# Attention, two mixture-of-experts layers: no zero products between the attention steps from the second step on

### What is the reference?

```python
def _attn_ref(q, k, v):                       # batch 8, heads 8, seq 576, head_dim 64
    Sp = S // 8
    k_p = k.reshape(B, H, Sp, 8, D).mean(axis=3)      # keys and values pooled by 8: 72 each
    v_p = v.reshape(B, H, Sp, 8, D).mean(axis=3)
    scores = scale * np.matmul(q, k_p.transpose(0, 1, 3, 2))
    attn = softmax(scores)                            # over 72
    return np.matmul(attn, v_p)

def reference(...):
    x = attn_out.transpose(0, 2, 1, 3).reshape(4608, 512)
    x = _moe_ref(x, ...)       # 8 experts, 512 -> 1024 -> 512, top 2 of noisy gates
    return _moe2_ref(x, ...)   # 8 experts, top 1
```

### What was edited?

The two groups of zero products are left out of every step in which `i` is 0 or more. Since both stand under `if tile(i + 1)`, only step i = -1 keeps them: 35 steps lose four zero products each, 140 in all. The waits around them stay. The zero products of the steps before i = -1, and those of the other stages, stay too.

```diff
@@ -1079,7 +1079,8 @@
                 if tile(i + 1):
                     pe.wait_ge(prob_ready, i + 2 + PRIMED)
                     pe.wait_ge(pT_ready, i + 1 + PRIMED)
-                    keep_warm(2, psT[:, 0, :])
+                    if i < 0:
+                        keep_warm(2, psT[:, 0, :])
                     for n, u, hd in units(i + 1):
                         t = pe.transpose(psT[0:SP, u // 4, u % 4 * P:(u % 4 + 1) * P],
                                          prob[:, (i + 1) % 2, n * SP:(n + 1) * SP], ident[:])
@@ -1130,7 +1131,8 @@
                 if tile(i + 1):
                     pe.wait_ge(xa_ready, i + 1 + PRIMED)
                     pe.wait_ge(lgh_done, i + 1 + PRIMED)
-                    keep_warm(2, psO[:, 0, :])
+                    if i < 0:
+                        keep_warm(2, psO[:, 0, :])
                     pe.wait_ge(pT_ready, i + 2 + PRIMED)
                     pair = (i + 1) // J
                     if (i + 1) % J == 0:
```

### Where does the old version spend its time?

One profiled execution on the slowest core, in us unless ns is written; L12 is line 12 of the kernel. 1 busy time (PEld: TensorE's weight loads), 2 busy tenths in 40 slices (PEclk: granted clock), 3 DMA queues, 4 the chain that ended last, 5 costly groups with the idle time before them and its releaser, 6 DMA issues.

```text
span 1910.5 us, 40519 instructions
## 1 busy us (share of the span) xinstructions
PE 1832.1 (96%) x11629; PEld 1494.1 (78%) x11630; DVE 543.4 (28%) x1178; ACT 495.1 (26%) x886; POOL 855.6 (45%) x842
## 2 busy tenths in 40 slices
PE   6999779999999999999999999988899999999997
PEld 4777558888888888888888888866788887788886
DVE  3566672222222222222222222202322222222221
ACT  2455342222222222222222222222222222222221
POOL 1547057263552733616337273151277638717210
PEclk8999889999999999999999999998799999999999
DMA  7886704243342432424325242154034323413100
GB/s 221 232 258 196 261 17 120 40 109 65 78 98 40 110 61 56 109 40 104 71 45 126 42 104 61 21 172 132 24 118 122 103 70 117 129 41 104 41 28 7
DMA packets 95436, 185.90 MB, mean 97 GB/s; under 512 B 22732, under 2 KB 24780, under 8 KB 95376
## 3 DMA queue, kind: packets, MB, share of 16 engines
q1 hardware_dynamic: 59760, 106.34, 18.7%
q0 software_dynamic: 24672, 58.75, 15.3%
q10 hardware_dynamic: 10944, 19.99, 3.1%
HBM read 138.23 MB, written 52.30 MB: 100 GB/s over the span
## 4 chain that ended last, share of the span: by engine, by line
PE 88%; DVE 3%; DMA 3%; issue 2%; SPq 1%; POOL 1%; ACT 1%; ACTq 0%; POOLq 0%; DVEq 0%
PE psQ L1199 12%; PE psQ L1201 12%; PE psS L1201 12%; PE psQ L1200 12%; PE psS L1200 12%; PE psS L1199 12%; PE psT L1228 5%; PE psX L1190 3%; PE psO L1140 2%; PE psT L1084 1%; DMA x2t<-x 1%; PE psS L1098 1%; PE psS L1169 1%; PE psT L1038 1%; PE psQ L1115 1%
## 5 line engine op out<-in xcount | busy, mean ns | idle before, releaser
L1199 PE MATMUL psQ<-W,hh 128*128 x976 | 394.0, 404 | 4.9 <-DVE hl L940 3.7
L1199 PE MATMUL psS<-W,xh 128*128 x976 | 392.0, 402 | 6.6 <-DVE xl L921 5.8
L1201 PE MATMUL psS<-W,xl 128*128 x976 | 384.0, 393 | 0.0
L1200 PE MATMUL psS<-W,xh 128*128 x976 | 383.2, 393 | 0.0
L1201 PE MATMUL psQ<-W,hl 128*128 x976 | 383.2, 393 | 0.0
L1200 PE MATMUL psQ<-W,hh 128*128 x976 | 381.5, 391 | 0.0
L523 POOL DMA_INDIRECT x<-y,scol x79 | 126.0, 1595 | 513.6 <-issue 260.6
L940 DVE TENSOR_TENSOR hl<-psT,hh 128x512 fp32r<-128x512 f32 x244 | 157.2, 686 | 631.7 <-ACT hh L702 631.7
L465 POOL TENSOR_TENSOR W<-raw,W 128x512 f32 x256 | 326.7, 1286 | 0.0
L688 ACT ACTIVATE y<-psQ,w_all 128x512 f32<-128x512 f32 x122 | 83.9, 688 | 619.6 <-PE psQ L1201 619.6
L1199 PEld LDWEIGHTS psS<-W,xh 128*128 128x128 f32 x976 | 184.6, 189 | 43.8 <-issue 8.1
(11 more groups left out here) (176 smaller groups left out, 1740.7 us busy)
## 6 DMA issues: line engine op xcount, KB each, us to landing
raw<-in_moe_w_dram SPq DMA_DIRECT2D x256, 256.0 KB, 2.6
ring<-in_k_dram SPq DMA_DIRECT2D x12, 768.0 KB, 7.4
ring<-in_v_dram SPq DMA_DIRECT2D x12, 768.0 KB, 11.4
x<-zeros SPq DMA_DIRECT2D x36, 256.0 KB, 2.9
x2t<-x ACTq DMA_DIRECT2D x18, 512.0 KB, 5.2
x<-xa ACTq DMA_DIRECT2D x16, 512.0 KB, 4.3
qb<-in_q_dram SPq DMA_DIRECT2D x6, 1024.0 KB, 18.7
xg<-x,gcol POOLq DMA_INDIRECT x122, 4.2
```

The source lines that it names most:

```text
L1199: pe.matmul(o, a, hi, start=(c == 0), stop=False)
L1200: pe.matmul(o, a, lo, start=False, stop=False)
L1201: last = pe.matmul(o, b_, hi, start=False, stop=(c == count - 1))
```

### What were the times without the change?

| | |
|---|---|
| time, median of 3 runs | 1902.51 us (1902.27 to 1902.6) |
| the profiled execution's own time | 1912.17 us |
| its span | 1910.5 us |
| TensorE matmul busy | 1832.1 us (96%) |
| VectorE, ScalarE, GpSimd busy | 543.4, 495.1, 855.6 us |
| mean granted TensorE clock over the span | 0.975 of full speed |
| moved by DMA | 185.90 MB |

### What did the forecast say?

TensorE was taken to bound attention; of 28 us from 35 steps, 7.5 us up to the values' landing plus 8.8 us behind it gave about 16 us, taken as 15.5 to the end: 1887 us, range 1876 to 1907.

### Did it help?

The kernel now needs 0.66% less time.

| | before | after |
|---|---|---|
| time, median of 8 runs each | 1902.55 us (1901.09 to 1910.18) | 1894.11 us (1884.63 to 1896.94) |
| ratio | | 0.9934, 95% interval 0.9915 to 0.9952 |
| span of the profiled execution | 1910.5 us | 1892.5 us |
| last `den` of attention starts at | 217.19 us | 207.58 us |
| mean granted TensorE clock | 0.975 | 0.971 |

The change makes the kernel faster: the whole interval of the ratio lies under 1. The medians are 8.4 us apart; the ratio comes to 12.6 us (1902.55 x 0.0066). Two of the eight runs of before took over 1909 us, which its median leaves aside. In the two profiles attention ends 9.6 us earlier (217.19 - 207.58), and that is where the gain lies.

The account below looks back on a forecast made before the run.

Parts of the forecast that it names:

- the sum for attention: Attention: 7.5 us up to the landing of the pooled values plus 8.8 us behind it, about 16 us gained.
- What a step gains: Each of 35 attention steps: psT pair 0.44 us, psO pair 0.4 us, about 0.8 us a step, 28 us.
- data that come at their own time: Attention: pooled values come by loads and GpSimd sums TensorE doesn't pace, issued 38 to 41 us apart; steps will wait.
- The sum's first term: Attention up to step 24: only some 7.5 us gained, from near 169.5 us to the landing; the rest spent waiting.
- the landing: Attention, step 24: the last pooled values, their way back issued at 157.5 us, arrive at 162 us.
- The sum's second term: Attention, the 11 steps behind step 24: each gains 0.8 us, 8.8 us.
- The way to the other side: Most of attention: TensorE's clock falls, steps stretch by about a fifth, time about 1912 us; chance 0.18 slower.

### Why was the prediction right, and where its terms were off?

The prediction was 1887 us, 15.5 us under before, with a range of 1876 to 1907. Measured were 1894.11 us, 8.4 us under before by the medians and 12.6 us by the ratio. The direction and the mechanism held; the sum for attention, 16.3 us, was too large (9.6 us in the profiles), and the time still lies inside because the range was wide.

**What a step gains: right.** A step is one tile of attention; two pairs of zero products were taken out of it, one ahead of the psT transposes and one ahead of the psO products. The prediction took 0.8 us a step: 0.44 us by which the psT pair delayed the transposes, and 0.4 us for the psO pair. Measured were 0.84 us: the step went from 4.38 to 3.54 us, and with keys from 4.70 to 3.86. TensorE remained the engine that sets the pace. With the psT pair alone taken out the step took 3.97 us, so each pair is worth about 0.4 us.

**That much of it would be lost again to data that come at their own time: right, and together with the transfers that bring them this is the main cause of the measured outcome.** The prediction had 28 us shrink to 16; measured, 35 steps times 0.84 us are 29.4 us, and attention became 9.9 us shorter in the profiles. The pooled values of the next of the four pairs of batches come through loads, GpSimd's sums and a way through DRAM at times of their own, and TensorE runs up to them and waits. With the loads of the values left out of both kernels, the change was worth 17.9 us by the ratios and 19.6 us by the medians (1899.44 to 1879.87 us), where it is worth 12.6 and 8.4 us with them. These loads took the wait away and a quarter of attention's transfers with it, so that run alone does not name the wait; two traces do. With zero products kept for three more steps TensorE came 4.1 us sooner to tile 24, and its wait for the last pair's values grew from 3.54 to 5.63 us, though they landed 2.0 us earlier. (In the profile after, this wait and the half clock behind it make 6.2 us of the 19.5 that are missing from 29.4.) In another kernel, the same up to tile 25, the clock rose sooner, and TensorE waited 4.17 us for the second pair's values, where the change had no wait. With the zero products ahead of the psO products put back the ratio was 0.9942, against 0.9934; this fits, but it proves little, since half of the gain (0.9967) lies within its interval (0.9916 to 0.9968) and the values came some 6 us earlier in its profile.

**The sum's first term, 7.5 us up to the landing: too large.** The prediction placed the landing at 162 us, from an issue at 157.5 us in the trace of before. In the profile after the issue came at 162.04 us and TensorE went on at 165.09, so 5.0 us had been gained (170.08 before). Half of the 4.5 us by which the issue was late came up while the values were written to DRAM (4.38 us and not 2.10). Nothing in the profiles ties the chain to TensorE, but it varies: in three profiles of kernels that differ from the change only in where zero products stand, the last issue came at 155.8, 159.4 and 159.9 us. One landing read from one trace was taken as fixed.

**The sum's second term, 11 steps of 0.8 us behind the landing: too large.** The clock was at half behind the wait (0.59 in 165 to 170 us), so the psO products there took 2.20 us and not 1.36. And the last three steps of attention, which have no new scores to make, gained 0.33 us each (3.87 to 3.54). Against 8.8 us predicted, 4.6 were gained behind the landing (9.6 - 5.0): 1.3 us were lost in the two steps at half clock, and 5.9 gained from tile 26 to the end.

**The way to the other side, a lower clock over most of attention: it did not come like that.** The prediction gave a slower kernel, by a clock that falls for want of work, a chance of 0.18. The clock was at half in three places, at the start until after 60 us and behind pauses of 2.6 and 3.5 us, and these three places, pauses included, miss 5.1, 6.4 and 6.2 us of what the steps should have gained; between them it stayed at 1.00 with no zero product in the stream, for instance in 65 to 100 us. The late rise at the start does not follow from the missing zero products alone: in 50 to 55 us the clock was 0.50 after the change and 1.00 in a kernel with the same program up to there. In the middle it fell only behind pauses, and not behind every one: behind those of 1.59, 1.93 and 1.02 us it stayed at 1.00, but behind one of 1.69 us in the kernel with zero products in three more steps it fell (0.66 in 95 to 100 us). Sixteen zero products put into the wait of 3.5 us kept the clock up, and the two steps behind it took 12.46 us and not 15.71. They did not make the whole kernel measurably faster (ratio 0.9933, against 0.9934).

**What the prediction did not have: holds in the middle of runs of products.** The kernel after has four in attention, 1.59, 2.63, 1.93 and 1.02 us, in sum 7.2 us, the kernel before two of 1.0 us. The prediction had no term for them. They do not need the change: the kernel before had one of 3.12 us with the values' loads left out. Three of the four fall where the DMA engines are full (shares of 1.00 to 1.17 in stretches of 5 us), the last one (0.72) right behind such a stretch (1.04).

**Still open:** what makes these holds. With the values' loads out one of 4.91 us remained, and with the ninth tile's loads out as well one of 2.39 us, while the ratio stayed at 0.9864 in both. How the 19.5 us divide between waits, holds and clock is read from one profile of each kernel; no run separates them. The runs of the kernel after are spread over 12 us, and the clock goes with it: 0.977 in its two fastest (1884.63 and 1888.11 us), 0.970 or 0.971 in its five slowest.

### What carries over to other kernels?

When work is taken out of the engine that sets the pace, look up when the data for its next section arrive, and whether that time depends on the engine at all; past that point every further microsecond taken out becomes a wait. Take such an arrival from several executions, not one. A pause of some microseconds on TensorE can cost twice, once as the wait and once as the half clock behind it: filler products belong into a pause, if anywhere, and not into a stream that is already dense. Here they shortened the two steps behind the pause by 3.3 us, and the kernel as a whole not measurably.

### What did the runs show of the hardware?

TensorE can stop in the middle of a run of products that wait for nothing. Packets of the DMA queue "instruction" (q8 in the profile; q1 is the queue of the bulk transfers) go with it. In the kernel with the change and without the values' loads the stop lasts from 123.0 to 127.9 us. The DMA view of 121 to 125 us and of 125 to 126 us (packets, MB, share of 16 engines):

```profile
q1 hardware_dynamic: 445, 0.83, 108.4%
```

```profile
q1 hardware_dynamic: 455, 0.19, 111.8%
q8 instruction: 1, 0.02, 7.9%
```

In 121 to 125 us q1's packets took 108.4% of the engines' time and no instruction packet moved; one moved between 125 and 126 us, and TensorE went on at 127.93. The same order stands, for instance, in the kernel after (packet in 102 to 103 us, on at 104.53) and in the kernel before (94 to 95, on at 97.30). It is not chance: the profiles of the eight kernels have 21 holds of 1 us or more in attention, and each of them ends 1.4 to 3.4 us after a packet of q8, though only some 23 such packets move in the 170 us of each. In the 4 us before these 21 packets q1 took 70 to 116% of the engines' time. None of the 106 packets with less before them was followed by such a hold; 59 others with as much were not either, so full engines alone do not make one. Over its whole span the kernel after shows:

```profile
q8 instruction: 40, 0.66, 0.1%
```

That is 16.5 KB a packet. The Trainium skill, "Advanced Engine Details and Errata", section "ISA Cache", gives a line of 16 KB, which holds 256 instructions, and the trace agrees in size. A step of this unrolled loop has about 80 products and as many weight loads, so by the skill's figure such a block is used up in about a step and a half, an estimate; 23 packets for the 36 tiles of attention agree with it. This order of events fits a block of instructions held up behind bulk transfers; no run here took the bulk transfers away altogether, so it is not shown to be the cause.
